# Turning q and k by VectorE block transposes from a blocked load, in place of TensorE transposes, from the fifth double on

### What does this kernel compute?

```python
# q, k, v: (4, 8, 576, 64); tokens = 4 * 576 = 2304; d_model 512, d_ff 1536
scores = (q @ k^T) / sqrt(64)
mask = (rel >= 0) & (rel < 64)              # rel = query position - key position
attn = exp(where(mask, scores, -1e9) - max)
attn = attn / (sum(attn) + 1e-9)
x = (attn @ v) as (2304, 512)
x = (sigmoid(x @ w_gate) * (x @ w_val)) @ w_out      # first MLP
out = ((x @ w_a) * (x @ w_b)) @ w_out2               # second MLP
```

### What does the change do?

From the fifth double on (`n >= FIRST_DOUBLES`), q and k are no longer loaded with queries on the partitions. Each is loaded by `load_blocks` (eight DMAs for q and eight for k in place of two and two), which puts 32x32 blocks where they stand in the turned matrix, with each block itself not yet turned; the piece that is contiguous in memory is 32 floats instead of 64. VectorE's `transpose` then turns each 32x32 block from SBUF to SBUF, once for q and once for k (`turn_blocks`), in place of TensorE's eight transposes, `unfill` and `copy_k`. The factor of -1/8 moves from `unfill` into the mask-and-max instruction, and the mask's value is divided by it. ScalarE keeps only the halo copy, which moves up behind the exponentials of the double before. The block transposes stand in the even step (the double's own first step), where `unfill` stood. GpSimd and SP wait for another event at the start.

```diff
@@ -33,11 +33,14 @@
 WIDTHS = [FIRST_COLS * UQ, CHUNK, CHUNK, CHUNK, TOKENS - 3 * CHUNK - FIRST_COLS * UQ]
 RING_AT = RING - WIDTHS[0]
 BIG = 3.0e38
-MASKED = 1.0e9
+SCALE = -float(HD) ** -0.5
+MASKED = 1.0e9 / SCALE
 assert COLS * UQ == SEQ and RING_AT % UQ == 0
 
 
 QK_IN, V_IN, W_IN = 4 * 16, 3 * 16, 2 * 16
+BLOCK = 32
+BLOCKS_IN = 2 * 8 * 16
 W_SLOTS = 3
 
 OUT_BANK, GATE_BANK, VALUE_BANK, ATT_BANK = 0, 4, 5, 6
...
@@ -142,6 +145,8 @@
 
         q_nat = att("q_nat", [UQ // QT, QK_BUFS, QT, 4 * HD])
         k_nat = att("k_nat", [UQ // QT, QK_BUFS, QT, 4 * HD])
+        q_blocks = place("q_blocks", A_ATT, [P, QK_BUFS, QT * 4 * HD])
+        k_blocks = place("k_blocks", A_ATT + QK_BUFS * QT * 4 * HD * 4, [P, QK_BUFS, QT * 4 * HD])
         v_nat = att("v_nat", [P, V_BUFS, UB, 4 * HD])
         q_t = att("q_t", [P, 2, 2, UQ])
         k_t = att("k_t", [P, 2, 2, WINDOW + UQ])
...
@@ -360,7 +367,10 @@
                     self.v, self.v_in, self.v_loads = v_second[:, n % V_BUFS, :, :], v_second_in[n % V_BUFS], 1
                 self.slot = n % 2
                 self.early = early
-                self.fill_bank = n % 2 * 2 if early else 2 if n == FIRST_DOUBLES else ATT_BANK
+                self.fill_bank = n % 2 * 2
+                self.late = n - FIRST_DOUBLES + 1
+                self.blocks_arrived = BLOCKS_IN * ((n - FIRST_DOUBLES) // QK_BUFS + 1)
+                self.halos = sum(i // 2 % COLS > 0 for i in range(n + 1))
 
                 self.score_banks = (GATE_BANK, ATT_BANK, 0) if n == 0 else (GATE_BANK if early else ATT_BANK,) * UB
                 self.probs = probs_b if early and n % 2 else probs_a
...
@@ -428,7 +438,7 @@
             pool.wait_ge(mixed, 1)
             out_dma(pool, 0)
             up_dmas(pool, 1)
-            pool.wait_ge(filled, FIRST_DOUBLES + 1)
+            pool.wait_ge(turned, 6)
             out_dma(pool, 1)
             up_dmas(pool, 2)
             out_dma(pool, 2)
...
@@ -476,10 +486,32 @@
                               k[b, heads, rows, :].rearrange("h p d -> p h d")).then_inc(
                                   first_in if i == 0 and t == 0 else qk_in[buf], 16)
 
+        def load_blocks(eng, to, source, i):
+
+            b, col, buf, head = i // 2 // COLS, i // 2 % COLS, i % QK_BUFS, i % 2 * 4
+            rows = slice(col * UQ, (col + 1) * UQ)
+            for r in range(2):
+                for j in range(2):
+                    at = slice((2 * r + j) * BLOCK, (2 * r + j + 1) * BLOCK)
+                    for p in range(2):
+                        eng.dma_start(
+                            to[at, buf, p * UQ:(p + 1) * UQ].rearrange("c (t d) -> c t d", d=BLOCK),
+                            source[b, head + 2 * p + r, rows, j * BLOCK:(j + 1) * BLOCK].rearrange(
+                                "(t c) d -> c t d", c=BLOCK)).then_inc(blocks_in[buf], 16)
+
         def load_qk(eng, i):
 
-            load_q(eng, i)
-            load_k(eng, i)
+            if i < FIRST_DOUBLES:
+                load_q(eng, i)
+                load_k(eng, i)
+                return
+            if i - QK_BUFS < FIRST_DOUBLES:
+                eng.wait_ge(filled, i - QK_BUFS + 1)
+            else:
+                eng.wait_ge(q_turned, i - QK_BUFS - FIRST_DOUBLES + 1)
+                eng.wait_ge(k_turned, i - QK_BUFS - FIRST_DOUBLES + 1)
+            load_blocks(eng, q_blocks, q, i)
+            load_blocks(eng, k_blocks, k, i)
 
         def load_v(eng, i):
 
...
@@ -561,7 +593,7 @@
             load_qk(sp, 4)
             load_v(sp, 3)
             load_qk(sp, 5)
-            sp.wait_ge(filled, FIRST_DOUBLES + 1)
+            sp.wait_ge(turned, 6)
             load_weights(0)
             load_weights(1)
             for s in range(CHUNKS * STEPS):
...
@@ -603,12 +635,7 @@
 
                 if d.n > 0:
                     pe.wait_ge(qk_in[d.qk_buf], d.qk_arrived)
-                if d.n == FIRST_DOUBLES:
-                    pe.wait_ge(unfilled, d.n)
-                    pe.wait_ge(k_copied, d.n)
-                elif not d.early:
-                    pe.wait_ge(turned_out, 2 * d.n)
-                elif d.n >= 2:
+                if d.n >= 2:
                     pe.wait_ge(unfilled, d.n - 1)
                     pe.wait_ge(k_copied, d.n - 1)
                     pe.wait_ge(maxed, 2)
...
@@ -633,12 +660,15 @@
 
             def score(d):
 
-                pe.wait_ge(unfilled, d.n + 1)
-                pe.wait_ge(k_copied, d.n + 1)
-                if not d.early:
+                if d.early:
+                    pe.wait_ge(unfilled, d.n + 1)
+                    pe.wait_ge(k_copied, d.n + 1)
+                    if d.n >= 1:
+                        pe.wait_ge(maxed, 2 * d.n)
+                else:
+                    pe.wait_ge(q_turned, d.late)
+                    pe.wait_ge(k_turned, d.late)
                     pe.wait_ge(turned_out, 2 * d.n)
-                elif d.n >= 1:
-                    pe.wait_ge(maxed, 2 * d.n)
                 for i in range(UB):
                     for p in range(2):
                         for r in range(2):
...
@@ -750,13 +780,11 @@
                     d = double_of(c, f)
                     if f == 0:
                         pe.wait_ge(mixed_lo, doubles_before(c))
-                        if d and s > 0:
-                            fill(d)
                     if s > 0:
                         up(s, f, 0, x_off, w, mixes)
                     mixes = None
-                    if d and s > 0:
-                        score(d) if f == 0 else fill(d)
+                    if d and s > 0 and f == 0:
+                        score(d)
                     if s > 0:
                         up(s, f, 1, x_off, w)
                     if to_mix:
...
@@ -884,7 +912,6 @@
             mix(first[1])
             up_first(0, 0, 0)
             turn_unit(first[2], 1)
-            fill(Double(FIRST_DOUBLES))
             turn_unit(first[3], 0)
             mix(first[2])
             turn_unit(first[3], 1)
...
@@ -920,15 +947,23 @@
                                        accum_out=row_sum[:, d.slot, r, i:i + 1])
                 e.then_inc(exped, 1)
 
+            def keep_halo(d):
+
+                if d.n - 2 < FIRST_DOUBLES:
+                    act.wait_ge(k_copied, d.n - 1)
+                else:
+                    act.wait_ge(k_turned, d.late - 2)
+                act.wait_ge(scored, d.n - 1)
+                act.copy(k_t[:, d.slot, :, 0:WINDOW], k_t[:, d.slot, :, UQ:UQ + WINDOW]).then_inc(halo, 1)
+
             def copy_k(d):
 
                 act.wait_ge(filled, d.n + 1)
                 if d.n >= 2:
                     act.wait_ge(scored, d.n - 1)
                 if d.col > 0:
-                    act.wait_ge(k_copied, d.n - 1)
-                    act.copy(k_t[:, d.slot, :, 0:WINDOW], k_t[:, d.slot, :, UQ:UQ + WINDOW]).then_inc(halo, 1)
-                    act.wait_ge(halo, sum(i // 2 % COLS > 0 for i in range(d.n + 1)))
+                    keep_halo(d)
+                    act.wait_ge(halo, d.halos)
                 act.copy(k_t[:, d.slot, :, WINDOW:], bank(d.fill_bank + 1, 0, 2 * UQ).rearrange("p (t n) -> p t n", t=2)
                          ).then_inc(k_copied, 1)
 
...
@@ -999,21 +1034,19 @@
                 for f in range(STEPS):
                     s = c * STEPS + f
                     d = double_of(c, f)
-                    if d and f == 0 and s > 0:
-                        copy_k(d)
                     if f + 1 < STEPS or c < CHUNKS - 1:
                         split_gv(c, f + 1)
                     if s > 0:
                         split_wo(s, f)
                     open_gate(s, w)
-                    if d and f > 0:
-                        copy_k(d)
                     if to_mix:
                         mix_hi(to_mix)
                         to_mix = None
                     if d:
                         exps(d, 0)
                         exps(d, 1)
+                        if d.n + 1 < DOUBLES and Double(d.n + 1).col > 0:
+                            keep_halo(Double(d.n + 1))
                     mix_follows = to_turn and f == STEPS - 1
                     if prep_at(s - 1) is not None and not mix_follows:
                         weights_hi(prep_at(s - 1))
...
@@ -1142,7 +1175,7 @@
             exps(first[3], 1)
             turned_copy_unit(first[2], 1)
             mix_hi(first[1])
-            copy_k(Double(FIRST_DOUBLES))
+            keep_halo(Double(FIRST_DOUBLES))
             turned_copy_unit(first[3], 0)
             mix_hi(first[2])
             turned_copy_unit(first[3], 1)
...
@@ -1170,7 +1203,7 @@
                     cols = slice(i * P, (i + 1) * P)
                     m = mask[:, 0 if d.col == 0 and i == 0 else 1, :]
                     t = dve.tensor_tensor_reduce(d.probs[:, r, cols], bank(d.score_banks[i] + r, i * P, (i + 1) * P), m,
-                                                 1.0, BIG, ALU.add, ALU.min, neg_max[:, d.slot, r, i:i + 1])
```

(24 more changed lines are left out.)

### What did one profiled run look like?

The page is one execution under the profiler, slowest core; times in us unless marked ns, Lnnn a source line. Parts: engine busy times, 40 slices in busy tenths (PEclk is TensorE's granted clock), DMA queues, the critical chain, the costliest instruction groups (busy, mean ns, idle before and its releaser), DMA issues.

```text
span 940.3 us, 17174 instructions
## 1 busy us (share of the span) xinstructions
PE 934.3 (99%) x6341; PEld 865.8 (92%) x6341; DVE 621.2 (66%) x1296; ACT 474.5 (50%) x944; POOL 181.6 (19%) x270
## 2 busy tenths in 40 slices
PE   8999999999999999999999999999999999999998
PEld 7999988888888888888899999999999999999998
DVE  6787685666656658546757466858576758564757
ACT  7787776665756657533344335334243424334232
POOL 3443333233143233333332000000000000000000
PEclk9999999999999999999999999999999999999999
DMA  9979789667868836946674396667796666967663
GB/s 207 268 207 317 184 275 298 157 201 235 251 197 253 236 113 213 299 129 236 243 291 135 134 345 249 228 245 259 285 361 235 246 232 248 327 250 264 224 247 135
DMA packets 147043, 222.38 MB, mean 236 GB/s; under 512 B 80656, under 2 KB 101648, under 8 KB 144656
## 3 DMA queue, kind: packets, MB, share of 16 engines
q1 hardware_dynamic: 130016, 170.42, 55.4%
q0 software_dynamic: 15200, 50.34, 16.4%
q10 hardware_dynamic: 1744, 0.52, 0.3%
HBM read 178.78 MB, written 42.47 MB: 235 GB/s over the span
## 4 chain that ended last, share of the span: by engine, by line
PE 98%; DVE 1%; issue 0%; POOL 0%; POOLq 0%; DVEq 0%
PE ps L691 16%; PE ps L693 16%; PE ps L692 16%; PE ps L832 14%; PE ps L830 14%; PE ps L831 14%; PE ps L683 2%; PE ps L646 2%; PE ps L659 2%; PE ps L624 1%; PE ps L625 1%; PE ps L632 0%; DVE probs_b L1172 0%; DVE q_t L1210 0%; DVE row_inv L1199 0%
## 5 line engine op out<-in xcount | busy, mean ns | idle before, releaser
L691 PE MATMUL ps<-x_hi,gv_hi 128*128 128x512 f32 (+2 forms) x488 | 180.4, 370 | 0.8 <-DVE neg_max L1172 0.8
L693 PE MATMUL ps<-x_hi,gv_lo 128*128 128x512 f32 (+2 forms) x488 | 178.2, 365 | 0.0
L692 PE MATMUL ps<-x_lo,gv_hi 128*128 128x512 f32 (+2 forms) x488 | 178.1, 365 | 0.0
L830 PE MATMUL ps<-xc,wc 128*128 128x384 f32 x504 | 170.2, 338 | 0.0
L831 PE MATMUL ps<-xc,wc 128*128 128x384 f32 x504 | 170.2, 338 | 0.0
L832 PE MATMUL ps<-xc,wc 128*128 128x384 f32 x504 | 170.2, 338 | 0.0
L1347 DVE TENSOR_TENSOR tt<-ps,tt 128x384 f32<-128x384 f32 x108 | 59.2, 556 | 83.5 <-PE ps L832 83.1
L236 POOL DMA_DIRECT2D w_raw<-in_moe_w_gate x60 | 45.5, 759 | 320.7 <-DVE wo_lo L1239 314.1
L832 PE MATMUL ps<-wc,hc_lo 128*128 128x256 f32 x378 | 106.9, 283 | 0.0
L830 PE MATMUL ps<-wc,hc_hi 128*128 128x256 f32 x378 | 106.9, 283 | 0.0
L831 PE MATMUL ps<-wc,hc_hi 128*128 128x256 f32 x378 | 106.9, 283 | 0.0
(11 more groups left out here) (112 smaller groups left out, 1703.0 us busy)
## 6 DMA issues: line engine op xcount, KB each, us to landing
wc<-wprep SPq DMA_DIRECT2D x54, 1024.0 KB, 6.9
wc<-wprep SPq DMA_DIRECT2D x54, 768.0 KB, 5.7
wprep<-p_out SPq DMA_DIRECT2D x18, 1792.0 KB, 7.0
w_raw<-in_moe_w_gate POOLq DMA_DIRECT2D x60, 256.0 KB, 4.0
w_raw<-in_moe_w_val POOLq DMA_DIRECT2D x60, 256.0 KB, 4.4
w_raw<-in_moe_w_out POOLq DMA_DIRECT2D x60, 256.0 KB, 4.5
v_nat<-in_v SPq DMA_DIRECT2D x58, 128.0 KB, 6.3
q_nat<-in_q SPq DMA_DIRECT2D x48, 96.0 KB, 4.6
```

The source lines that it names most:

```text
L691: pe.matmul(dst, w_h, m_h, start=first, stop=False)
L692: pe.matmul(dst, w_h, m_l, start=False, stop=False)
L693: return pe.matmul(dst, w_l, m_h, start=False, stop=last)
L830: pe.matmul(dst, s_h, m_h, start=opens, stop=False, skip_group_check=True)
```

### How long did it take before?

| what | value |
|---|---|
| time, median of 3 runs | 940.97 us (940.72 to 940.97) |
| span of the profiled execution | 940.3 us |
| TensorE (PE) busy | 934.3 us, 99% of the span |
| PE share of the chain that ended last | 98% |
| granted TensorE clock | tenths of 9 or more in all 40 slices |
| VectorE (DVE) busy | 621.2 us, 66% |
| ScalarE (ACT) busy | 474.5 us, 50% |
| GpSimd (POOL) busy | 181.6 us, 19% |
| DMA packets, all and under 512 B | 147043 and 80656 |
| SP's DMA queue (q1) | 130016 packets, 170.42 MB, 55.4% of 16 engines |
| DVE add of 128x384 f32 with a PSUM operand (L1347) | 556 ns mean |
| q_nat loads, SP | 48 issues, 96.0 KB each, 4.6 us to landing (median) |

### Did it help?

The kernel needs nearly the same time, 0.22% more.

The kernel got no faster: 942.13 us (median; 941.2 to 946.67) against 940.97 us before, a ratio of 1.0022 with a 95% interval of 1.0012 to 1.0033. That is 1.2 us more, where 11 us less was forecast. The profiled execution is the longest of the changed kernel's eight (946.67 us, span 944.9 us), so its trace shows some 4.5 us more loss than the median.

What follows compares the result with a forecast made beforehand. The prediction took TensorE to bound the kernel, busy for 99% of the span. Twenty fills removed, 14.0 us, less 3 us for the start and chunk 0 together, gave 11.0 us off: 930 us, range 925 to 942.

Steps and rivals of the forecast that it cites:

- the fills: On TensorE's path: twenty fills removed at 0.70 us each, 14.0 us in all coming off the end.
- That term: SP's queue: twelve more issues add about 6 us per double, nearly filling it; 3 us subtracted for chunk 0 and start.
- The start: Fifth double's sixteen loads ahead of fourth's v load, and VectorE waiting for blocks, may hold TensorE 2 to 3 us, once.
- VectorE's two transposes: Two 128x384 transposes at 0.56 us each, 0.56 us more per double on VectorE, busy 39.6 of 50 us; should hide.
- The rival mechanism: Packets saturate the DMA engines, or issues cost about 1 us each: some 948 us; slower given 0.16 overall.

### Why was the prediction wrong?

**Taking the fills (TensorE's transposes of q and k) from TensorE gives about what was forecast.** The prediction counted 0.70 us per double and 14.0 us for twenty. Between its stalls the changed kernel gains 0.72 us per double on the kernel before (3.62 us over five doubles of chunk 1). With the new waits taken away, by half as many block loads (which leaves part of q and k other data than the kernel needs) and by another order of v load and transposes, a kernel without the fills took 928.29 us against 941.06, 12.8 us less, and its profiled execution was 14.3 us shorter. This step held.

**The main cause: SP's in-order issue queue is full in the first chunk and at the start.** The prediction wrote that twelve more issues per double "nearly" fill the queue, and charged 3 us for this and for the start together; the measured loss against the 14.0 us is 15.2 us. That term was mis-sized. It took the durations of issues from the quickest rows of chunk 1, 0.5 to 0.7 us each; between those rows, in the same view, two k loads took 2.77 us and three v loads 3.19. In chunk 0 of the kernel before, the q, k and v issues took 1.07 us each in the mean, and its trace already had 14.0 us of issuing in a period of 15.7 us (four weight loads took 4.25 us, three v loads 4.24). The changed kernel's SP took 19.3 and then 17.7 us, unbroken, against the 15.0 us that TensorE needs for the same two steps. Twelve more issues of 0.44 us on top of 14.0 us also make 19.3 us, but not term by term: in that period q and k rose from 5.0 to 11.7 us, and v fell from 4.2 to 2.3. SP falls 2.7 to 4.3 us back per double, the lead of the prefetch is used up, and at 111 us TensorE waits 3.9 us for a v load. When only the issues were halved, with bytes and VectorE's work as in the changed kernel and 1.4% fewer packets, the time was 931.53 us: 10.6 us of the loss is the number of issues. In that trace the first MLP step begins 0.3 us behind the kernel before and not 8.5, and chunk 1 begins 2.8 us ahead and not 12.3 behind, so both the start and chunk 0 pay for the issues. The Trainium skill (DMA: Bandwidth & Descriptors, Rules for kernel authors) says that transfers under 64 KB pay mostly overhead and should be joined. The trace agrees for the issue side: 24 KB took 0.44 us of the queue to issue, and 48 KB in one DMA 0.47 to 0.69 us (medians for k and q).

**The start costs far more than the 2 to 3 us forecast, and for two reasons at one place.** At the first MLP step the changed kernel is 8.5 us behind in its profiled execution, the longest of eight; a kernel with the same start, profiled at 941.05 us, is 7.0 us behind. SP spends 8.3 us (13.88 to 22.19) on the fifth double's sixteen issues before the fourth's v load, for which TensorE waits 4.2 us. And VectorE, in order, waits for the same blocks, 4.2 us, before it finishes work for the first four doubles. The prediction named both, but they hide each other: moving the v load ahead gained nothing (943.43 us), and TensorE then waited 5.9 us on VectorE. With the turn of the fifth double also moved last, the time fell by 6.1 us to 937.29.

**Idle TensorE costs more than the idle time.** The prediction left this out. After the 3.9 us wait for v the granted clock was 0.50 from 115 to 120 us, which is 1.2 GHz of 2.4, and matmuls started 0.32 us apart in place of 0.17. Over the first 50 us the mean granted clock was 0.86, where before it was 1.00; with the new waits removed it was 1.00 again. The clock also goes with the spread of the changed kernel's times: the executions of about 942 us had mean clocks of 0.995 or 0.996, that of 946.67 us 0.989. How much of the loss is the clock and how much the waits was not measured apart. The Trainium skill (TensorE: Matmul & The Clock Gate, HAM oscillation) tells of a kernel whose waits for DMA throw TensorE back to half clock each time; this trace agrees.

**VectorE's two transposes do not hide at chunk starts.** The prediction said that the added work should hide. In the middle of a chunk it does. At the start of chunks 1, 2 and 3 both transposes stand behind the output copies of the chunk before and directly ahead of the scores, where one copy stood before, and TensorE waits 2.6 us for them in all. Put ahead of those copies, they left a kernel of 939.81 us, 2.3 us less than the changed one.

**The rival mechanism, small packets loading the DMA engines, has a lesser share.** 34560 more packets raised the queue's engine time from 520.9 to 531.0 us (55.4% of 940.3 and 56.2% of 944.9), and the DMA share of 50 to 100 us fell from 0.92 to 0.86. With sixteen issues but long pieces the time was 937.83 us, 4.3 us less than the changed kernel's: the blocks landed sooner at the start (VectorE waited 0.4 us for them and not 4.2), and in chunk 0 two periods of SP's issues took 32.5 us and not 37.0. So the short pieces cost time partly through SP's queue, by longer issues. The Trainium skill (DMA: Bandwidth & Descriptors, Specifications) puts the size below which a transfer loses line rate at 512 B; the run agrees in direction, with 128 B against 768 B.

These parts overlap, so their sum is no ledger. To be explained are 15.2 us (14.0 of gain forecast and 1.2 of loss measured). Fewer issues, the start's order and the chunk starts' order together brought 13.8 us (942.13 to 928.29). Whether the 1.4 us that remain come from the small packets or from VectorE's load was not settled.

### What carries over to other kernels?

Before adding DMA issues to an in-order queue, add up that queue's issue times in the busiest period, with that period's own durations, and compare the sum with the period; once it is over, what comes late is whatever stands behind the new issues, here v, and not the new loads. An engine that waits in order for a new load delays all that stands behind it, so put its first use last. And when two waits end at nearly the same moment, removing one shows nothing: remove both.

### What did the runs show of the hardware?

- A DMA issue from SP took 0.42 us for 32 pieces of 768 B, 0.44 us for 192 pieces of 128 B, and 0.47 to 0.69 us for 384 pieces (medians). In the medians the count of pieces matters little. But an issue has no fixed price: from 45 to 120 us the mean q or k issue took 0.52 us with pieces of 768 B, 0.64 us with pieces of 128 B, and 1.07 us in the kernel before, which has four of them per double and not sixteen. Single issues took up to 3.5 us in the kernel before, 3.1 us in the changed one and 3.8 us with half the issues.
- VectorE's 32x32 block transpose of 128x384 float32 took 0.57 us for q and 0.53 us for k, much like the 0.56 us of the scaled copy from PSUM that it replaced.
- The granted clock fell to 0.50 from about 22 us on at the start of the changed kernel, after waits of only 0.77 and 0.68 us on TensorE. The traces with half the issues and with the long pieces show the same; the other four experiments have the same two waits and stayed at 1.00 there. What tips it was not settled.
